# Order of two VectorE operations in the attention stage of a fused attention, expert and MLP kernel

## The diff under test

In VectorE's stage the call of `x_out_pair` (in stage g = 3) stands in front of `add_bias(n + 3)`, and no longer behind it. No operation is added or removed.

```diff
                 if g == 5 and m >= 0:
                     divide(m)
+                if g == 3 and m >= 1:
+                    x_out_pair(m - 1)
                 if n + 3 < ALL:
                     add_bias(n + 3)
-                if g == 3 and m >= 1:
-                    x_out_pair(m - 1)
```

## The program it belongs to

```python
# q, k, v: (4, 8, 576, 64) float32
rel = pos[:, None] - pos[None, :]
mask = (rel >= 0) & (rel < 128)
scores = np.where(mask, q @ k.T / 8 + slope[h] * -abs(rel), -1e9)
attn = exp(scores - max(scores))
attn = attn / (sum(attn) + 1e-9)
x = attn @ v                       # then reshaped to (2304, 512)
# experts: out += P[:, e:e+1] * (relu(x @ w1[e]) @ w2[e]),  P by Sinkhorn
# MLP:     h = out @ w_in;  (h * cos(h)) @ w_out
```

## Baseline

| what | value |
|---|---|
| time, median of 3 runs | 2047.22 us (2046.78 to 2048.36) |
| the profiled execution, its own time | 2044.1 us |
| its span in the profile | 2042.3 us |
| PE (TensorE matmul) busy | 2012.5 us, 99% |
| DVE (VectorE) busy | 978.0 us, 48% |
| ACT (ScalarE) busy | 701.5 us, 34% |
| POOL (GpSimd) busy | 678.0 us, 33% |
| chain that ended last | PE 96%; DVE 2%; issue 1%; ACT 1% |

### One profiled run, no edit

The page is one execution under the profiler, slowest core; times in us unless marked ns, Lnnn a source line. Parts: engine busy times, 40 slices in busy tenths (PEclk is TensorE's granted clock), DMA queues, the critical chain, the costliest instruction groups (busy, mean ns, idle before and its releaser), DMA issues.

```text
span 2042.3 us, 33095 instructions
## 1 busy us (share of the span) xinstructions
PE 2012.5 (99%) x11030; PEld 1798.8 (88%) x11030; DVE 978.0 (48%) x2022; ACT 701.5 (34%) x1689; POOL 678.0 (33%) x642
## 2 busy tenths in 40 slices
PE   8889999999999999999999999999999999999999
PEld 6668888998998998999989989989989898998998
DVE  5553455554433433434434434344344357766666
ACT  7772221222222222212212212212222355655655
POOL 3364522241314222231314232222313597423210
PEclk9999999999999999999999999999999999999999
DMA  5477744645636545546446455446455578645543
GB/s 152 127 251 295 297 185 181 236 159 207 233 150 238 195 177 229 206 158 236 193 172 257 159 206 231 172 198 236 156 209 230 213 288 313 269 165 200 231 160 154
DMA packets 99147, 424.99 MB, mean 208 GB/s; under 512 B 28432, under 2 KB 28432, under 8 KB 93968
## 3 DMA queue, kind: packets, MB, share of 16 engines
q1 hardware_dynamic: 99088, 424.20, 54.1%
HBM read 386.42 MB, written 37.75 MB: 208 GB/s over the span
## 4 chain that ended last, share of the span: by engine, by line
PE 96%; DVE 2%; issue 1%; ACT 1%; DMA 0%; DVEq 0%; SPq 0%; ACTq 0%
PE bank L636 33%; PE bank L653 31%; PE mix_bank L653 16%; PE mix_bank L636 9%; PE bank L548 2%; PE mix_bank L586 2%; PE bank L569 2%; PE bank L599 1%; DVE h_lo L1190 1%; PE bank L670 0%; DVE h_turn L1176 0%; PE mix_bank L599 0%; DVE h_gate L1183 0%; PE bank L709 0%; DMA q_raw<-in_qT 0%
## 5 line engine op out<-in xcount | busy, mean ns | idle before, releaser
L636 PE MATMUL bank<-ring,w 128*128 128x384 f32 x3960 | 721.4, 335 | 3.2 <-ACT h_turn L822 2.2
L636 PEld LDWEIGHTS bank<-ring,w 128*128 128x128 f32 x3960 | 690.7, 188 | 10.1 <-ACT h_turn L822 3.5
L653 PE MATMUL bank<-w,h_hi 128*128 128x512 f32 x1920 | 592.9, 390 | 0.0
L822 ACT ACTIVATE h_turn<-bank 128x384 f32<-128x384 f32 x360 | 176.5, 490 | 1021.6 <-PE bank L636 1020.2
L653 PEld LDWEIGHTS bank<-w,h_hi 128*128 128x128 f32 x1920 | 359.5, 188 | 72.2
L653 PE MATMUL bank<-w,h_lo 128*128 128x512 f32 x960 | 375.0, 391 | 0.0
L653 PE MATMUL mix_bank<-w,h_hi 128*128 128x512 f32 x960 | 297.3, 391 | 2.3 <-DVE h_lo L1190 2.2
L430 POOL CAST w<-raw 128x512 fp32r<-128x512 f32 x80 | 51.8, 647 | 615.1 <-PE bank L636 615.1
L1096 DVE SCALAR_TENSOR_TENSOR h_lo<-bank,h_hi 128x384 fp32r<-128x384 f32 x288 | 159.4, 554 | 155.5 <-ACT h_hi L827 151.0
L636 PE MATMUL mix_bank<-ring,w 128*128 128x384 f32 x1080 | 216.8, 335 | 0.0
L653 PEld LDWEIGHTS mix_bank<-w,h_hi 128*128 128x128 f32 x960 | 179.2, 188 | 40.7 <-DVE h_lo L1190 4.4
(11 more groups left out here) (111 smaller groups left out, 1754.9 us busy)
## 6 DMA issues: line engine op xcount, KB each, us to landing
ring<-operands SPq DMA_DIRECT2D x420, 768.0 KB, 8.1
operands<-staged SPq DMA_DIRECT2D x42, 768.0 KB, 4.5
raw<-in_wA SPq DMA_DIRECT2D x20, 1024.0 KB, 10.4
raw<-in_wB SPq DMA_DIRECT2D x20, 1024.0 KB, 6.0
k_raw<-in_kT SPq DMA_DIRECT2D x16, 288.0 KB, 2.8
q_raw<-in_qT SPq DMA_DIRECT2D x16, 288.0 KB, 3.3
out<-y SPq DMA_DIRECT2D x18, 256.0 KB, 2.8
vv<-in_v SPq DMA_DIRECT2D x32, 128.0 KB, 2.9
```

Source lines behind the costliest of these rows:

```text
L636: last = nc.tensor.matmul(bank[4 * f + PRODUCT_BANK[i]][:, 0:TOK], w1[:, i, w, c, fs], ring[:, i, x, c, :], start=(c == 0 and s == 0 and i ...
L653: last = nc.tensor.matmul(bank[Y_BANK[SUB * j + n]][:, :], h[:, j, f, ns], w2[:, w, f, :], start=(f == order[0] and s == 0), stop=(f == or ...
L822: nc.scalar.activation(h_turn[:, j, f, :], bank[src][:, 0:TOK], ACT.Copy, scale=scale).then_inc(kept, 1)
```

## On the chip

Change in run time: -0.62%.

The changed kernel takes 2034.70 us (median of 4 runs, 2033.55 to 2036.21), the kernel before 2047.36 us (4 runs, 2046.78 to 2048.36): a ratio of 0.9938 with a 95% interval of 0.9921 to 0.9955, or 12.7 us less. The profiled execution took 2033.55 us, its span is 2031.8 us. The profiled execution of before, at 2044.1 us, was one of its faster ones; differences of single executions over the whole span are therefore worth less here than the medians, and I compare stages.

A forecast was written before the change was run, and what follows sets the result against it. The prediction took TensorE to bound attention and the experts behind it; removing the gap in 14 pairs gave 2047.2 - 14.6 = 2032.6 us. It forecast 2032.7 us, range 2030.6 to 2036.5.

The forecast's parts named there:

- The bound and the wait: Attention: TensorE bounds it, and its first mix of the pair waits 1.08 us for VectorE's scaling of x.
- VectorE's order of work: VectorE in attention: bias addition starts 0.1 us later; work ends at about 116.6, before the next is wanted at 116.86.
- The gain per pair: Attention, pairs 1 to 14: the gap before the first mix goes, 14 times 1.04 us, 14.6 us in all.
- The gain stays to the end: Experts behind attention: TensorE-bound, so the gain stays, unless GpSimd's operand builds and transfers hold back 1 or 2 us.

## Looking back

### Why the prediction was right, and where its terms were off

The forecast was 2032.7 us, in a range of 2030.6 to 2036.5; it came to 2034.7.

- **The bound and the wait (right).** The prediction named TensorE as the bound of attention, and VectorE's scaling of x as what its first mix of each pair waited for, though the profile calls that time "issue". With the wait removed and VectorE's order left as it was, and a single PSUM operand in the scaling, the kernel took 2035.41 us against 2046.52: 11.1 of the 12.7 us. The rest is smaller than the scatter of the runs (2.6 and 2.7 us within either kernel). The traces point to VectorE's later work, which now starts 0.6 us earlier in its pair and so has more room when a small operation of it is held up beside GpSimd: four pairs took 9.01, 9.53, 8.68 and 8.49 us in that run and 8.2 to 8.3 us in the others; in the changed kernel the same four took 8.23, 8.36, 8.31 and 8.23. With the scaling moved further back, the gap grew from 1.08 to 1.68 us per pair and the kernel took 2054.47 us against 2047.09. So the main cause of the measured gain is shown: the scaling now runs in idle time of VectorE, while TensorE transposes, and TensorE no longer waits for it. The mix and the scaling share a PSUM bank, and the Trainium skill's "PSUM — Partial Sum Buffer", section "PSUM bank collisions raise a hardware error", asks for such a pair to be ordered by a semaphore; no run here left out the order on one bank.
- **VectorE's order of work (right, with less room than said).** The prediction let the biased scores start 0.1 us later and VectorE be done 0.26 us before the next scores. Measured, they start 0.13 us later in their pair, and VectorE is idle for 0.18 us before the additions on the next scores.
- **The gain per pair (a little too small).** The prediction counted the gap alone, 14 times 1.04, or 14.6 us. The later pairs went from 9.38 to 8.24 us, by 1.14 us, and the early ones from 9.32 to 8.23, by 1.09 us, since the mix behind the gap also went from 0.88 to 0.81 us in the chain. By the last large mix of attention the profiled changed kernel was 15.75 us ahead, 1.12 us for each of 14 pairs.
- **The gain stays to the end (the step that missed).** The prediction left 1 or 2 us for GpSimd's operand builds and their transfers, but not in the sum, and the handover from attention to the experts took 3.6 us. At the start of the gate logits, the routing products behind the first expert products, only 12.14 us of the 15.75 were left, which is about the measured 12.7. That the time fell into the range so rests in part on two misses of opposite sign, 1.2 us more gained in attention and 3.6 us lost behind it. In the changed kernel TensorE waited 1.95 us for the first operand of the experts, and its granted clock then went to about half (0.54 of full from 141 to 144 us), so that two products took 3.82 us and not 2.30. The load of that operand is issued after attention's last scores, and moved up by 147.62 - 131.84 = 15.8 us. The 1 MB load of weights ahead of it in the same queue is issued behind a store of what GpSimd builds, and moved up by 143.72 - 131.00 = 12.7 us only. The distance between them shrank from 3.9 to 0.8 us, with the DMA engines at 0.97 to 1.03 of their time, and the operand took 8.6 us to land where it had taken 4.4. The Trainium skill, "DMA: Bandwidth & Descriptors", section "Queues, rings and completion order", says that each DMA engine takes the descriptors of one ring in order, and the landing times agree. With the weights loaded behind the operands in the changed kernel, the operand landed in 4.5 us, wait and slow clock were gone, the logits started 2.3 us earlier, and the time was 2032.49 us; the same move in the kernel before gave nothing (2046.93 against 2047.09). The kernel with the old order and without the wait agrees: its weights were issued 1.4 us ahead of the operand, which took 8.3 us to land, and TensorE waited 2.02 us for it.
- **What stays open.** The profiled executions differ by another 1.6 us in the first period of the MLP (12.14 us ahead before it, 10.54 after). The profiled execution of before was 3 us below its median, and runs of the changed kernel differ among themselves by 2.7 us, so the cause stays open. The share of the gain that VectorE's earlier work has stays open too.

### What to carry to other kernels

An engine that runs its instructions in order should be given first what another engine, the bound one, waits for, as soon as its inputs are there before those of the work beside it: here 0.73 us of work moved into 2.4 us of idle time took about 1.12 us off each of 14 pairs, with no work removed. A gap that a profile calls "issue" may be a wait on a semaphore; read in the code what the first instruction behind the gap waits for, and check that the release falls just before its start. When a stage gets shorter, look for transfers whose issue is tied to another engine (here a load behind a store of what GpSimd builds): they do not move up as far, and may now sit right in front of what the next stage needs first.

### What the runs showed of the hardware

- The length of a gap alone did not decide whether TensorE's granted clock fell from its level of 2.4 to that of 1.2 GHz. It fell to 0.50 after an idle time of 1.95 us (changed kernel, at 138.54), of 2.32 us (old order with the scaling on two SBUF operands, at 100.28), of 1.56 us (scaling moved further back, at 160.43), and after two of 1.08 and 0.81 us with one product of 1.30 us between them (kernel before with the weights later, from 159.75). The regular gaps of 1.08 and 1.68 us in every pair left it at 1.00, and so did a gap of 2.02 us (old order without the wait, at 141.19). What sets these cases apart is not shown. A short wait can so cost nearly twice its length: in the changed kernel 1.95 us of waiting and 1.52 us of slower products.
- A small VectorE operation from SBUF to SBUF took up to ten times as long beside GpSimd: the addition on a 128x10 tile took 0.17 us in most pairs, and 1.74 us in the kernel before where GpSimd's first operand build began. It ended as GpSimd's operation did:

```profile
88.34 1.81 POOL L479 TENSOR_TENSOR staged<-x,staged 128x768 fp32r<-128x768 f32 x1
88.44 1.74 DVE L986 TENSOR_SCALAR sums<-sums 128x10 f32<-128x10 f32 x1
```
